# The first bias sum of a step moves ahead of the attention scores on TensorE

## The edit

In a step with bias tiles TensorE issues the first of the two sums before the scores of step s + 3 where it issued it after them. The second sum stays between the turning of the probabilities and the product with v. No other engine's program is touched.

```diff
         for s in range(-LEAD, NS):
+            if s in bias_steps:
+                made.sum(pe, tile(s))
             if s + LEAD < NS:
                 scores(s + LEAD)
-            if s in bias_steps:
-                made.sum(pe, tile(s))
             if s == 0:
                 for t in (made.ONE - 2, made.ONE - 1):
                     made.wait_flushed(pe, t)
             if s >= 0:
                 turn_tile(s)
             if s in bias_steps:
                 made.sum(pe, tile(s) + 1)
             if s > 0:
                 product(s - 1)
```

## What the kernel has to compute

```
scores = q k^T / sqrt(D)                                  # B=4, H=8, S=576, D=64
x    = log1p(|i - j|) / log1p(max(i, 1))
bias = relu(x * w1 + b1) @ w2                             # hidden 32, one bias per head
attn = softmax(scores + bias);  a = attn @ v              # -> 2304 tokens x 512
h    = max(a@w1, a@w2, a@w3) @ w_out                      # d_ff 768
out  = (sigmoid(h@w_gate) * (h@w_val)) @ moe2_w_out       # d_ff 1536
```

## The kernel as it stood

| what | value |
|---|---|
| time, median of 3 runs | 1002.9 us (1002.47 to 1003.33) |
| the profiled execution's own time, its span | 1002.91 us, 1001.1 us |
| TensorE busy over the span; VectorE; ScalarE; GpSimd | 96%; 65%; 45%; 23% |
| 38 to 84 us: TensorE, VectorE, ScalarE busy | 38.56, 41.99, 39.34 of 46 us |
| 84 to 106 us: TensorE busy | 21.94 of 22 us |
| waits, 35 to 92 us: TensorE's bias sums for ScalarE's evacuations | 6.9 us, 9 times, longest 1.4 us |
| waits, 35 to 92 us: the same for VectorE's evacuations | 0.5 us, once |
| granted TensorE clock, all slices | 1.00 |

### One profiled run, no edit

One profiled execution on the slowest core, in us unless ns is written; L12 is line 12 of the kernel. 1 busy time (PEld: TensorE's weight loads), 2 busy tenths in 40 slices (PEclk: granted clock), 3 DMA queues, 4 the chain that ended last, 5 costly groups with the idle time before them and its releaser, 6 DMA issues.

```text
span 1001.1 us, 21689 instructions
## 1 busy us (share of the span) xinstructions
PE 962.4 (96%) x8662; PEld 866.9 (87%) x8662; DVE 646.2 (65%) x1456; ACT 448.6 (45%) x1055; POOL 227.7 (23%) x349
## 2 busy tenths in 40 slices
PE   5789999999999999999999999999999999999998
PEld 2347888788779999999999999999999999788886
DVE  7997677876778875867847567576766658512110
ACT  6898888878774211112235552423233233413110
POOL 0134656556576301110010041211111110000000
PEclk9999999999999999999999999999999999999999
DMA  4875546453131031121342212231312108534320
GB/s 144 309 235 152 182 161 196 131 147 111 52 107 47 23 116 33 36 92 64 107 149 74 72 49 86 88 112 50 114 48 91 72 26 294 179 111 142 113 87 32
DMA packets 80756, 110.94 MB, mean 111 GB/s; under 512 B 7696, under 2 KB 49296, under 8 KB 80656
## 3 DMA queue, kind: packets, MB, share of 16 engines
q1 hardware_dynamic: 80656, 109.56, 34.0%
HBM read 67.97 MB, written 41.56 MB: 109 GB/s over the span
## 4 chain that ended last, share of the span: by engine, by line
PE 84%; DVE 10%; issue 2%; ACT 2%; POOL 1%; DMA 1%; DVEq 0%; SPq 0%; POOLq 0%; ACTq 0%
PE bank L1677 45%; PE bank L1714 15%; PE at_score L689 8%; PE at_out L713 6%; PE bank L1697 6%; DVE at_prob L522 4%; DVE pb_unit L220 2%; PE at_turn_lower L650 2%; PE at_score L271 1%; ACT bias_out L246 1%; PE pb_acc L271 1%; DVE t_lo L895 1%; DVE at_prob_rem L522 1%; PE at_score L682 1%; DMA h_raw<-scratch_h 1%
## 5 line engine op out<-in xcount | busy, mean ns | idle before, releaser
L1677 PE MATMUL bank<-t_hi,u_hi 128*128 128x288 f32 x1176 | 346.3, 294 | 2.6 <-DVE u_v L1329 1.7
L1677 PE MATMUL bank<-t_hi,u_lo 128*128 128x288 f32 x1176 | 346.9, 295 | 0.0
L1677 PE MATMUL bank<-t_lo,u_hi 128*128 128x288 f32 x1176 | 346.6, 295 | 0.0
L1677 PEld LDWEIGHTS bank<-t_hi,u_hi 128*128 128x128 f32 x1176 | 220.9, 188 | 4.2 <-DVE u_v L1329 2.4
L1677 PEld LDWEIGHTS bank<-t_lo,u_hi 128*128 128x128 f32 x1176 | 221.0, 188 | 0.0
L1677 PEld LDWEIGHTS bank<-t_hi,u_lo 128*128 128x128 f32 x1176 | 221.0, 188 | 0.0
L1517 ACT COPY u_p<-bank 128x288 f32<-128x288 f32 x84 | 33.2, 395 | 232.1 <-PE bank L1677 232.1
L522 DVE CUSTOM_DVE_ANT_0 at_prob<-at_score,ai_bias 128x576 f32<-128x576 f32 x128 | 91.8, 755 | 44.0 <-PE at_score L689 42.3
L492 POOL TENSOR_SCALAR at_prob<-at_prob,at_rinv 128x576 f32<-128x576 f32 x128 | 94.3, 749 | 89.4 <-DVE at_rinv L530 89.4
L577 ACT ACTIVATE at_prob<-at_prob,at_low 128x576 f32<-128x576 f32 x128 | 98.5, 774 | 0.0
L713 PE MATMUL at_out<-at_pt,ai_qkv 128*64 128x128 f32 (+1 forms) x1600 | 96.8, 267 | 0.5 <-ACT at_xo L597 0.5
(11 more groups left out here) (107 smaller groups left out, 1643.6 us busy)
## 6 DMA issues: line engine op xcount, KB each, us to landing
scratch_g<-u_r SPq DMA_DIRECT2D x24, 576.0 KB, 2.9
g_raw<-scratch_g SPq DMA_DIRECT2D x8, 1536.0 KB, 6.8
scratch_bias<-bias_out SPq DMA_DIRECT2D x36, 295.5 KB, 4.6
ai_qkv<-in_qkv SPq DMA_DIRECT2D x16, 608.0 KB, 5.5
scratch_h<-u_r SPq DMA_DIRECT2D x12, 576.0 KB, 3.1
h_raw<-scratch_h SPq DMA_DIRECT2D x8, 864.0 KB, 4.8
ai_qkv<-in_qkv SPq DMA_DIRECT2D x16, 320.0 KB, 5.1
ai_bias<-scratch_bias SPq DMA_DIRECT2D x16, 288.0 KB, 2.8
```

Of the source, the lines that this page charges most:

```text
L1677: last = nc.tensor.matmul(to, w[:, weight, kt], t[c][:, act, kt], start=(k < 4 and kt == 0 and s == 0), stop=(kt == 1 and s == 2), skip_gr ...
```

## Measured

New time over old: 1.0182, so slower.

The change made the kernel slower: 1022.06 us (median of 5 runs, 1019.25 to 1023.64) against 1003.33 us (5 runs, 1002.47 to 1004.07), a ratio of 1.0182, with a 95% interval of 1.017 to 1.0193. That is 18 to 19 us where 7.6 were forecast, and outside the range.

A forecast was written before the change was run, and what follows sets the result against it. In the touched steps (about 24 to 84 us) VectorE, working with hardly a gap, was taken as the bound, not TensorE. 3.3 + 5.4 - 0.7 + 0.5 = 8.5 us, less a little for overlap: 1010.5 us, range 1005.5 to 1014.

The forecast's parts named there:

- TensorE isn't the limit, so the question is what the new order does to VectorE.: Steps at about 24 to 84 us: TensorE idles for others while VectorE works with hardly a gap.
- The forecast of 3.3 us from maxima to scores: Steps before any softmax tile is turned: first three maxima, first sum, then scores take 3.3 us against 2.14.
- Three stalls of 1.1 us before any tile is turned: Three steps before any softmax tile is turned: VectorE idles about 1.1 us in each, 3.3 us lost.
- The loop through VectorE's evacuation: Six later steps where VectorE evacuates the second sum: loop of 6.5 us against 5.76, about 5.4 us lost in six.
- 0.7 won elsewhere: Steps where ScalarE evacuates both sums: a little, perhaps 0.7 us, is won.
- 0.5 lost at the end: Last step that the change touches: some 0.5 us is lost.
- the 1.5 that was the most forecast for a step: Six later steps with VectorE's evacuation: shorter steps were to lose more, from 0.4 to 1.5 us each.
- Less a little for overlap: Whole sum: the 8.5 us of added time was to shrink a little because losses overlap, giving 1010.5 us.
- If VectorE has more slack, the 6.9 us of waits for the evacuation vanish.: Counter-case: nine waits for evacuation, 6.9 us, leave TensorE's path and the kernel ends at 996; chance of faster 0.07.
- Behind the bias steps nothing comes back.: Behind 84 us: TensorE is busy without a gap and returns nothing of the loss.

## Afterwards

### Why the prediction was wrong

The direction and the cause that it gave were right, and the size was not: it forecast 1010.5 us, 7.6 more than before, and 1022.06 were measured, 18.7 more.

**The main cause.** The first sum, and with it the scores, must now wait for VectorE's maxima or evacuation, while VectorE's next work is to read these scores; so the two engines, which had overlapped, wait for one another in turn. That alone costs about 11 us: with TensorE's idle times filled by extra matmuls, so that its clock stayed at 1.00, the changed kernel still took 1014.63 us, 11.6 more than before, about 0.6 of which came with the extra matmuls. The waits left TensorE idle for 1.35 to 3.1 us at a time, its granted clock fell to half behind five of these idle times, between 27 and 62 us, and the scores took 2.45 us in place of 1.32 just where VectorE waited for them. That costs the other 7.9 us: with the extra matmuls the steps up to s = 1 took so much less, and the later ones, where the clock had not fallen, gained nothing.

**"TensorE isn't the limit, so the question is what the new order does to VectorE."** This is the step that failed: it was right before the change and not after it. All terms of the sum used TensorE's durations of before. The change put scores and first sum onto VectorE's path, and with that TensorE's speed too; and it made the idle times behind which that speed went down; the sum had nothing for this, and it cost 7.9 us. The forecast of 3.3 us from maxima to scores was 1.07 + 0.88 + 1.32 at full clock; in the changed kernel the sum took 1.44 and the scores 2.45. The Trainium skill ("TensorE: Matmul & The Clock Gate", section "HAM oscillation — how this bites in real kernels") describes a kernel whose short groups of matmuls lie behind waits, so that each group starts at the lower clock. The trace agrees in kind, in five of the twelve steps: 0.54 in the stretch behind a 2.0 us idle time, 1.00 before it.

**Three stalls of 1.1 us before any tile is turned: 3.3 us.** In the steps s = -3 to -1 VectorE was to wait while its maxima, the first sum and the scores ran one behind the other. Right in mechanism, undersized. With the new order in these three steps alone the kernel took 6.2 us more, 1.6 of which are the clock's, since it fell in the last of the three. The rest, 4.6, is 1.5 a step: the sum had left out the time from one engine's end to the next one's start, 0.15 us from the maxima to the first sum (33.12 + 1.07 to 34.34 in the changed kernel) and 0.18 from the scores to their reading (35.72 + 2.45 to 38.35). At full clock s = -2 took 5.14 us from first sum to first sum, 1.4 more than the 3.76 of before (TensorE's scores, 29.97 to 33.73), and VectorE idled 1.73 and 1.46 us for the scores in the first two steps.

**The loop through VectorE's evacuation: 6.5 us a step, 5.4 us in six, 0.7 won elsewhere and 0.5 lost at the end.** From s = 0 on all sums share one bank, so the next first sum waits for VectorE's evacuation of the last one. The length of the loop was about right: 6.70 us between the evacuations in the last pair of steps. What it costs was too low: with the order changed from s = 0 on alone, the kernel took 8.4 us more; without the 1.7 of one step at the lower clock that is 6.7, against 5.2 forecast. With the clock held by extra matmuls, the six steps took 0.6 to 2.1 us more each than before, 7.0 in all, from scores to scores. Most was lost in s = 0 (6.34 us where it had been 4.20), above the 1.5 that was the most forecast for a step: there the first sum also waited 1.90 us for maxima, as in the three steps before it.

**"Less a little for overlap": 8.5 became 7.6.** Nothing came off: the two parts, each measured alone and without the clock's share, are 4.6 and 6.7, and 11.3 together, as much as both cost in one kernel.

**"If VectorE has more slack, the 6.9 us of waits for the evacuation vanish."** They were exchanged for others: in the changed kernel TensorE's first sums waited 10.4 us for VectorE's evacuations, where it had been 0.5.

**Behind the bias steps nothing comes back.** Right: TensorE is busy 201 of the next 210 us in both.

### What to carry to other kernels

When an instruction is moved ahead on one engine, look at what it waits for: everything behind it in that engine's order now waits for that too, and if the engine that it waits for needs one of these next, two engines that overlapped take turns. An engine that isn't the limit still has to be costed at the speed that it will have after the change: new idle times on TensorE can halve its clock, and on a path that closes through it this cost 7.9 us here, beside some 11 for the waits themselves. A few matmuls without use in the idle times are a cheap test of how much of a loss is the clock.

### What the runs showed of the hardware

- The granted clock fell behind idle times of TensorE of 1.35 to 3.1 us, and not each time, so the length of the idle time alone doesn't decide it; what does stays open here. Some rows: in the changed kernel an idle time of 1.35 us was followed by 0.51, and one of 2.21 us, in s = 5, by 1.00. With the same program up to that point, the kernel that has the new order only in s < 0 kept 1.00 behind the same 1.35 us and fell two steps later. With extra matmuls in the idle times of all steps none was longer than 1.83 us between 28 and 97 us, and it never fell.
- In finely cut stretches the clock was near 0.5 or 1.00, and between where a stretch held a change. The Trainium skill ("TensorE: Matmul & The Clock Gate", section "Part 1: The HAM clock gate (the "warmup" mystery)") says that the granted share is binary, half or full (the third state that it names needs three busy cores of a die, and this program runs on one). The rows agree, with 0.50 and 0.51 in stretches within a low phase.
- It makes the time uncertain: the changed kernel's five runs had mean clocks of 0.993 (1019.25 and 1019.88 us), 0.990 (1022.06 and 1022.09) and 0.988 (1023.64), a spread of 4.4 us, where the kernel before spread over 1.6 and the one with extra matmuls in all steps over 0.9.
